# Router logits of a delta-rule kernel: one row tile per chunk from the third on, turned in one chunk and multiplied in the next

### Which function is being tuned?

```python
# attention: per batch and head (4 x 8), 768 steps, head size 48
k_n = k / (norm(k) + 1e-6)
for t in range(S):
    y[:, :, t] = q_t @ state
    state += beta_t * outer(k_t, v_t - state.T @ k_t)
x = y.transpose(0, 2, 1, 3).reshape(3072, 384)
# first MoE, top 1 of 8 experts
logits = x @ w_gate                      # 384 x 8
e = argmax(logits); gate = softmax(logits)[e]
x = gate * (relu(x @ w1[e]) @ w2[e])     # 384 -> 1024 -> 384
# dense layer
h = x @ w_in; out = (h * sigmoid(h)) @ w_out   # 384 -> 2048 -> 384
```

### What does the change do?

The three loops `for k_ in logit_tiles(c)` go. From chunk index 2 on, each chunk c turns row tile c - 2, and from index 3 on it multiplies tile c - 3, turned in the chunk before, ahead of that turn. Turned rows use columns 0 to 383 of bank 5, and the logits of up to 16 tiles the 128 columns behind them; ScalarE copies the first 16 tiles' logits out when tile 16 is turned, DVE the last 8 at the end. Three row buffers in SBUF instead of six.

```diff
-    NX = 6
+    NX = 3
+    HL = (512 - DM) // E
...
-        begun = [0]
-        for c in range(NC):
-            begun.append(min(begun[-1] + 3, max(c - 2, 0)) if c >= NC - LEAD else 0)
-        logit_tiles = lambda c: range(begun[c], begun[c + 1])
+        logit_cols = lambda k_: slice(DM + k_ % HL * E, DM + (k_ % HL + 1) * E)
-        logit_bank, turn_bank = bank[0], bank[1]
+        turn_bank = bank[5]
...  # SyncE
             for c in range(NC):
+                if c >= 2:
+                    load_rows(c - 2)
...
-                while rows_loaded < min(begun[min(c + 2, NC)], max(c - 1, 0)):
-                    load_rows(rows_loaded)
-                    rows_loaded += 1
...
-            for k_ in range(rows_loaded, NT):
-                load_rows(k_)
+            load_rows(NT - 2)
+            load_rows(NT - 1)
...  # TensorE, turn_rows
                 if k_:
                     pe.wait_ge(xt_copied, k_)
-                else:
-                    pe.wait_ge(a_copied, NC)
-                    pe.wait_ge(p_masked, NC)
-                    pe.wait_ge(wg_load, 16)
...  # logits
+                if k_ == HL:
+                    pe.wait_ge(l_copied, 1)
+                if k_ == 0:
+                    pe.wait_ge(wg_load, 16)
-                    m = pe.matmul(logit_bank[:, k_ * E:(k_ + 1) * E], XT[:, k_ % 2, kd * P:(kd + 1) * P], wg[:, kd], ...)
+                    m = pe.matmul(turn_bank[:, logit_cols(k_)], XT[:, k_ % 2, kd * P:(kd + 1) * P], wg[:, kd], ...)
...  # the loop over the chunks
-                for k_ in logit_tiles(c):
-                    turn_rows(k_)
-                    logits(k_)
+                if c >= 3:
+                    logits(c - 3)
+                if c >= 2:
+                    turn_rows(c - 2)
             outputs(NC - 1)
-            for k_ in range(begun[NC], NT):
+            for k_ in range(NT - 2, NT):
+                logits(k_ - 1)
                 turn_rows(k_)
-                logits(k_)
+            logits(NT - 1)
...  # ScalarE
+                if k_ == HL:
+                    act.copy(L[:, 0:HL].rearrange("p n e -> p (n e)"), turn_bank[:, DM:DM + HL * E]).then_inc(l_copied, 1)
...
-                for k_ in logit_tiles(c):
-                    copy_rows(k_)
+                if c >= 2:
+                    copy_rows(c - 2)
...  # DVE
-            dve.tensor_copy(L[:], logit_bank[:, 0:NT * E].rearrange("p (n e) -> p n e", n=NT)).then_inc(l_copied, 1)
+            dve.tensor_copy(L[:, HL:].rearrange("p n e -> p (n e)"), turn_bank[:, DM:DM + (NT - HL) * E]).then_inc(l_copied, 1)
```

More of the change, by code:

```diff
@@ L65, in build @@
         slot_new = sb("slot_new", [P, SLOTS], I32)
+        L = sb("L", [P, NT, E])
         ident = sb("ident", [P, P])
@@ L104, in build @@
             sbm = lambda name, shape, dt=F32: moe.enter_context(nc.sbuf_tensor(name, shape, dt))
-            L = sbm("L", [P, NT, E])
             top = sbm("top", [P, NT])
@@ L293, in _ @@
             sp.dma_start(wg[:], w_gate).then_inc(wg_load, 16)
-            rows_loaded = 0
             for c in range(NC):
+                if c >= 2:
+                    load_rows(c - 2)
                 if 1 <= c and c - 1 + NQ < NC:
@@ L419, in logits @@
                 pe.wait_ge(xt_copied, k_ + 1)
+                if k_ == HL:
+                    pe.wait_ge(l_copied, 1)
+                if k_ == 0:
+                    pe.wait_ge(wg_load, 16)
                 for kd in range(KD):
-                    m = pe.matmul(logit_bank[:, k_ * E:(k_ + 1) * E], XT[:, k_ % 2, kd * P:(kd + 1) * P], wg[:, kd], start=kd == 0, stop=kd == KD - 1)
+                    m = pe.matmul(turn_bank[:, logit_cols(k_)], XT[:, k_ % 2, kd * P:(kd + 1) * P], wg[:, kd], start=kd == 0, stop=kd == KD - 1)
                 m.then_inc(logits_mm, 1)
@@ L612, in _ @@
                     convert(i, 1)
-                for k_ in logit_tiles(c):
-                    copy_rows(k_)
+                if c >= 2:
+                    copy_rows(c - 2)
             take_y(NC - 1)
-            for k_ in range(begun[NC], NT):
-                copy_rows(k_)
+            copy_rows(NT - 2)
+            copy_rows(NT - 1)
             def load_piece(i):
@@ L640, in _ @@
                 act.wait_ge(parts_store[i], all_parts(i))
-            act.wait_ge(l_copied, 1)
+            act.wait_ge(l_copied, 2)
             load_piece(0)
@@ L859, in _ @@
             dve.wait_ge(logits_mm, NT)
-            dve.tensor_copy(L[:], logit_bank[:, 0:NT * E].rearrange("p (n e) -> p n e", n=NT)).then_inc(l_copied, 1)
-            dve.wait_ge(l_copied, 1)
+            dve.tensor_copy(L[:, HL:].rearrange("p n e -> p (n e)"), turn_bank[:, DM:DM + (NT - HL) * E]).then_inc(l_copied, 1)
+            dve.wait_ge(l_copied, 2)
             dve.tensor_reduce(top[:], L[:], AX_X, ALU.max).then_inc(rt_dve, 1)
```

### What did one profiled run look like?

The page is one execution under the profiler, slowest core; times in us unless marked ns, Lnnn a source line. Parts: engine busy times, 40 slices in busy tenths (PEclk is TensorE's granted clock), DMA queues, the critical chain, the costliest instruction groups (busy, mean ns, idle before and its releaser), DMA issues.

```text
span 1159.8 us, 32477 instructions
## 1 busy us (share of the span) xinstructions
PE 933.3 (80%) x14557; PEld 663.7 (57%) x14557; DVE 489.4 (42%) x999; ACT 318.6 (27%) x559; POOL 61.7 (5%) x76
## 2 busy tenths in 40 slices
PE   4366665666777752999999999498999999999998
PEld 4366655655656642777777878243545546454464
DVE  4986767677453124322232222265335160522500
ACT  1212221322232310322322322154234150422400
POOL 1000000000000001000100100301010100000000
PEclk9965555555565565999999999698999999999999
DMA  9466866656544636386886670300010100000000
GB/s 253 135 203 178 249 181 205 191 189 198 188 152 152 199 126 251 139 315 228 300 308 259 257 259 28 84 5 28 11 45 4 46 7 21 8 13 16 1 28 28
DMA packets 68042, 159.10 MB, mean 137 GB/s; under 512 B 32368, under 2 KB 42608, under 8 KB 63424
## 3 DMA queue, kind: packets, MB, share of 16 engines
q1 hardware_dynamic: 58912, 133.83, 34.6%
q0 software_dynamic: 3520, 10.82, 3.4%
q10 hardware_dynamic: 5472, 12.39, 3.0%
HBM read 163.49 MB, written 40.70 MB: 176 GB/s over the span
## 4 chain that ended last, share of the span: by engine, by line
PE 71%; issue 9%; DVE 8%; ACT 6%; DMA 4%; SPq 1%; POOL 1%; ACTq 0%; DVEq 0%
PE bank L516 14%; PE s_bank L529 11%; PE s_bank L493 10%; PE bank L482 7%; PE bank L529 5%; PE bank L353 3%; PE s_bank L387 3%; PE bank L376 3%; PE bank L402 3%; PE bank L365 3%; PE bank L421 3%; PE bank L398 3%; DMA W<-w_parts 2%; ACT S_sb L565 1%; PE bank L415 1%
## 5 line engine op out<-in xcount | busy, mean ns | idle before, releaser
L516 PE MATMUL bank<-xT,WI 128*128 128x512 f16 x864 | 197.0, 392 | 8.5 <-DVE xT L966 8.5
L516 PEld LDWEIGHTS bank<-xT,WI 128*128 128x128 f16 x864 | 86.4, 101 | 117.7 <-issue 12.7
L493 PE MATMUL s_bank<-W,hT 128*128 128x384 f16 x744 | 126.0, 326 | 10.6 <-DVE hT L951 9.4
L482 PE MATMUL bank<-xsT,W 128*128 128x128 f16 x2232 | 131.4, 220 | 1.7 <-issue 1.2
L482 PEld LDWEIGHTS bank<-xsT,W 128*128 128x128 f16 x2232 | 128.6, 99 | 3.2 <-issue 1.8
L529 PE MATMUL s_bank<-WO,gT 128*128 128x384 f16 x768 | 126.3, 326 | 0.0
L529 PEld LDWEIGHTS s_bank<-WO,gT 128*128 128x128 f16 x768 | 75.1, 98 | 50.0
L493 PEld LDWEIGHTS s_bank<-W,hT 128*128 128x128 f16 x744 | 71.2, 98 | 56.2 <-issue 10.6
L977 DVE TENSOR_TENSOR gT<-g,gT 128x512 f16<-128x512 f32 x96 | 66.4, 692 | 65.7 <-ACT gT L684 65.7
L684 ACT CAST gT<-g 128x512 f16<-128x512 f32 x96 | 59.3, 618 | 81.2 <-DVE g L975 81.2
L975 DVE TENSOR_TENSOR g<-bank,sig 128x512 f32<-128x512 f32 x96 | 65.6, 683 | 21.0 <-ACT sig L680 21.0
(11 more groups left out here) (125 smaller groups left out, 966.4 us busy)
## 6 DMA issues: line engine op xcount, KB each, us to landing
W<-w_parts SPq DMA_DIRECT2D x62, 1536.0 KB
stage<-in_w SPq DMA_DIRECT2D x32, 768.0 KB, 7.1
w_parts<-parts SPq DMA_DIRECT2D x32, 768.0 KB, 5.1
KQ<-in_kq SPq DMA_DIRECT2D x48, 192.0 KB, 5.9
KV<-in_kv SPq DMA_DIRECT2D x24, 384.0 KB, 7.8
y_sorted<-ys ACTq DMA_DIRECT2D x31, 192.0 KB, 4.2
x_rows<-Y_sb SPq DMA_DIRECT2D x96, 48.0 KB, 2.1
x_homes<-x_rows SPq DMA_DIRECT2D x24, 192.0 KB, 2.8
```

What stands on the lines that cost most here:

```text
L482: m = pe.matmul(b[:, f_ * P:(f_ + 1) * P], w1h(j % NW, pw)[:, kd, fi * P:(fi + 1) * P], xsT[:, j % 2, px, kd * P:(kd + 1) * P], start=(kd ...
L493: m = pe.matmul(b[:, 0:DM], hT[:, j % 2, ph, fi * P:(fi + 1) * P], w2h(j % NW, pw)[:, fi, :], start=(fi == 0 and t == 0), stop=(fi == KF - ...
L516: m = pe.matmul(bank[2 + t % 3][:], wi(pw)[:, kd, fi * P:(fi + 1) * P], xT[:, n % 2, px, kd], start=(kd == 0 and i == 0), stop=(kd == KD - ...
```

### How long did it take before?

| | |
|---|---|
| time, median of 3 runs | 1167.59 us (1166.0 to 1168.96) |
| profiled execution: own time / span | 1161.61 / 1159.8 us |
| PE busy, of the span | 933.3 us (80%) |
| DVE / ACT busy | 489.4 / 318.6 us |
| turns of rows (L415) | x72, first at 286.3, last at 427.4 us |
| copy of the logits to SBUF (L860) starts | 429.89 us |
| PE busy, DVE busy, granted clock, 200 to 250 us | 34.25, 34.63, 0.53 |
| the same, 350 to 400 us | 35.52, 13.49, 0.50 |

### What happened to the run time?

The kernel now needs 2.9% less time.

The changed kernel takes 1133.39 us (median, 1128.52 to 1137.77), the kernel before 1168.01 us (1166.0 to 1168.96). The ratio is 0.9705, 95% interval 0.9663 to 0.9747: 34.6 us less. The profiled execution took 1133.26 us, its span is 1131.5 us, against 1161.61 and 1159.8 us before.

A forecast was written before the change was run, and what follows sets the result against it. From the third chunk on, TensorE's serial order was taken to bound the kernel. Terms: -55 (late tiles out) +10 (seven back) +10 (late issue time) +14 (early tiles) -3 (tail) = -24 us, giving 1143 us, range 1123 to 1160.

The forecast's parts named there:

- Taking 20 tiles of 2.76 us out, 55 us, and putting seven back, 10 us: Chunks 17 to 23: removing 20 serial row tiles saves 55 us; one tile in each of seven costs 1.4 us, 10 us.
- Shortened late chunks get 10 us of issue time back: Seven late chunks: once shortened, each gets back 1.5 us of TensorE's issue time, a cost of 10 us.
- Early tiles cost 14 us: 14 earlier chunks: one added tile each costs 20 us, of which slower chunks absorb part of the issue time, leaving 14.
- Issue time follows the number of instructions: Earlier chunks: issue, 28.3% of the chain or some 4 us a chunk, was assumed to follow the instruction count.
- Tail, one serial tile less, 3 us: After the last chunk: two serial tiles instead of three, 3 us less.
- The way to the other side: Issue absorbs nothing, row-load stalls cost early chunks 42 us, weight transfers hold late chunks at 16.5 us: 1193 us; slower: 0.07.

### Why was the prediction right?

The forecast was 1143 us, 1123 to 1160, from 1168: a gain of 24 us. Measured was 1133.39 us, 34.6 us less, ratio 0.9705 (0.9663 to 0.9747). The direction and the main mechanism held. The early tiles were priced far too high, and in the late chunks three errors nearly cancelled.

**The main cause** is that up to three row tiles in a row, each with turn, ScalarE's copy and logits in series, no longer stand between the late chunks. The stretch from the residual of chunk 16 to that of chunk 23 went from 129.77 to 94.27 us, 35.5 us less. The wait for the copied rows in it fell from 19.7 us to nothing, PE's busy time by 31.3 us, and issue time rose by 15.6 us. Two runs show that both halves of the change are needed: with the tiles spread but turned and multiplied in the same chunk the kernel took 1150.74 us, and with three tiles per late chunk but each multiplied a step later 1161.38 us.

**Taking 20 tiles of 2.76 us out, 55 us, and putting seven back, 10 us: both terms were too small.** From the first turn to the end of the last logits of each chunk the 20 tiles took 63.4 us. The 2.76 us were read from second and third tiles, whose logits wait 0.57 us for their copy. The first tile of each chunk waited 1.2 to 2.3 us, as its copy stands on ScalarE behind the state copy (0.80 us) and often a weight conversion (0.85 us):

```profile
323.63 1.45 PE L421 MATMUL bank<-wg,XT 128*128 128x8 f32 x6 [1.55 <-ACT XT L584]
```

The seven put back were priced at 1.4 us, as if 0.9 us of each fell into an old wait for the state copy. The late chunks before had no such wait, as the tiles filled it, so each adds its full 2.3 us, 16 us in all. PE's busy time and the waits for copies together fell by 51.0 us where these two terms gave 45. The tiles account for 47 of it; the granted clock was 0.61 instead of 0.54, but that faster matmuls of the attention made up the rest is not shown.

**Shortened late chunks get 10 us of issue time back: right in kind, too small.** It grew from 11.6 to 27.2 us, 15.6 us, though the work of the attention there was the same. Where the serial tiles had stood, instructions could arrive during the waits: with turn and multiplication in the same chunk, which put 10.8 us of copy waits back into this stretch, issue time was 20.8 us. So 45 less 10 and 51.0 less 15.6 both give 35 us; that this sum came out is in part luck.

**Early tiles cost 14 us: the term that was most mis-sized.** They cost 4.0 us by the two traces (203.66 to 207.67 us for 14 chunks). With the first 13 tiles left out the same stretch took 207.34 us, 0.3 us less than with them, and the whole kernel 1125.94 us, 7 us less, most of it in stretches whose work was the same. The prediction took 0.9 us of each tile out of the wait for the state copy, which is right (12.7 us of waits became none), and let issue time absorb a further 6 of 20 us. Issue time was 57.3 us before and 60.6 with the 13 tiles left out, against 54.5 in the changed kernel, so it absorbed 3 to 6 us. The rest, which the sum did not hold, shows as faster small matmuls of the attention: at half clock the added tiles are 13 x 1.45 + 14 x 0.88 = 31 us of work, and PE was busy only 19.2 us more, with the granted clock up from 0.52 to 0.57. With each tile's work done twice the clock was 0.63, and 56 us of work cost 25 us. These shares are means of the two levels, 1.2 and 2.4 GHz. By the Trainium skill ("TensorE: Matmul & The Clock Gate", "Part 1: The HAM clock gate") the engine is at 1.2 GHz by default and activity releases the throttle; 0.52, 0.57 and 0.63 with growing work agree with that. The small step is not clear of the spread, though: in three kernels with at most one tile in this stretch it was 0.52, 0.53 and 0.56. Nor does a faster engine shorten a chunk by itself: in the run with the tiles back in the late chunks the early stretch had 4.4 us less PE time than before, at 0.56, and took 204.24 us against 203.66, with issue time up from 57.3 to 62.1 us.

**Issue time follows the number of instructions: it is their arrival, but not in proportion.** The prediction only assumed it, and gave each chunk 320 small matmuls where an early one, with gram, has 384. PE has 29,114 instructions and the queue named "instruction" 114 transfers, 255 instructions for each. The Trainium skill ("Runtime: NRT & Kernel Launch", "Instruction fetch mechanics") has instructions refilled in blocks of 256; twelve transfers less for 3072 instructions less, in the run without the state part of the outputs, agree. The traces tie the waits to these transfers. Each of the 304 waits of PE on issue in the early and late stretches of the eight traces ended 1.2 to 1.8 us after a transfer of this queue had ended, and moments picked at random would lie so in about one case in seven. The longest one in the changed kernel lasted 5.59 us, up to 368.92 us. From 358.9 to 366.5 us this queue moved nothing, and from 366.5 to 367.6 us one block:

```profile
q8 instruction: 1, 0.02, 5.4%
```

The same section of the skill has the crossing of a block mostly hidden, and here the measurement decides: a quarter of the chain of waits among the chunks was issue time (26.4% in the early stretch of the changed kernel). In proportion it is not: leaving out 64 of the small matmuls per chunk, 18% of TensorE's instructions in the two stretches and 24 x 1.5 = 36 us of its time, shortened these by 34.7 us and lowered issue time by 11%, from 81.7 to 72.5 us, and brought the kernel to 1091.67 us, 42 us less. Leaving out 13 tiles, 30 us of TensorE's time in 18 instructions a chunk, brought at most 7 us.

**The transfers of weights hold the stage up.** With 28 of 32 loads of 768 KB left out the kernel took 1098.47 us, 35 us less with the same instructions. About 17 us of that is issue time, 13.7 us PE's busy time at a higher granted clock, and the rest lies outside the two stretches. A block's own transfer took 1.0 us (median) in the changed kernel and 1.1 us with the loads left out, so the weights do not lengthen it. What they change is when it begins, or when it is asked for; which of the two, no run here shows.

**Tail, one serial tile less, 3 us: 1.7 us.** From the last residual to the copy of the logits it went from 23.88 to 22.17 us. A row tile's load landed after 6.8 us (median) instead of 2.8, beside the transfers of weights; with 28 of these left out it took 4.4 us. In the tail TensorE waited twice for such a load, 6.3 us in all:

```profile
391.62 0.90 PE L405 MATMUL bank<-ident,x_homes 128*128 128x128 f32 x3 [5.03 <-DMA x_homes<-x_rows]
```

**The way to the other side did not come about.** It had turns stalled on row loads in each early chunk and late chunks held at 16.5 us by weight transfers. No turn of the changed kernel's early or late stretch shows a wait for a load, and a late chunk took 94.27 / 7 = 13.5 us. One late chunk did show such a hold, with both the weight load and TensorE's instructions late at the same time:

```profile
367.13 0.84 ACT L574 ACTIVATE parts<-stage 128x768 f16<-128x768 f32 x1 [8.33 <-DMA stage<-in_w]
...
368.92 0.52 PE L370 MATMUL bank<-X_sb,Tt 32*32 32x48 f32 x10 [5.59 <-issue]
```

The profiled pair differs by 28.3 us and the medians by 34.6. Up to the copy of the logits the changed kernel is 32.6 us ahead (429.89 to 397.33). From there to the end the profiled executions took 729.9 us before and 734.2 us after, with the same program there, so 4 us of the difference is the spread between executions.

### What carries over to other kernels?

Work that goes turn, copy, multiply should be cut at the copy, with each half in another round of a loop whose engine has gaps: here that hides the copy and brings 34 us, where the spread alone brought 17 and the cut alone 4. In a stage of many tiny matmuls, price a change by the instructions that it adds as well as by its engine time: 30 us of work in 18 instructions a chunk cost at most 7 us, while leaving out 36 us of work in 3072 short instructions gave 36 to 42 us. Read a serial chain's first link by itself: the first tile of a chunk waited up to 2.3 us where the others waited 0.57. Expect issue time to come back where serial waits are taken away, 15.6 us here.

### What did the runs show of the hardware?

- TensorE's instructions arrive in transfers of about 256. Two groups of 64 matmuls with their weight loads are that many, done in 3.0 us at half clock, and in the two stretches of the changed kernel no transfer began less than 3.3 us after the one before (median 4.3). All 304 issue waits of the eight traces, up to 5.6 us long in the changed kernel, ended 1.2 to 1.8 us after a transfer.
- Issue time shrinks when the engine waits for something else (54.5 to 45.4 us as 19.4 us of copy waits came in), and was longer where the same matmuls ran faster (57.3, 60.6 and 62.1 us at a granted clock of 0.52, 0.53 and 0.56, one trace each).
- Less transfer traffic came with a higher granted clock of the same work: 0.63 instead of 0.57 in the early stretch with 28 weight loads left out. Why is not shown; TensorE's idle time was shorter there.
